# Prologue and opening of a two-layer kernel in a new order, with four subtractions of the last group moved to GpSimd

**Profiler page.** The page is one execution under the profiler, slowest core; times in us unless marked ns, Lnnn a source line. Parts: engine busy times, 40 slices in busy tenths (PEclk is TensorE's granted clock), DMA queues, the critical chain, the costliest instruction groups (busy, mean ns, idle before and its releaser), DMA issues.

```text
span 810.6 us, 13787 instructions
## 1 busy us (share of the span) xinstructions
PE 798.7 (99%) x5076; PEld 651.1 (80%) x5076; DVE 488.3 (60%) x817; ACT 374.4 (46%) x813; POOL 468.7 (58%) x408
## 2 busy tenths in 40 slices
PE   8999999999999999999999999999999999999998
PEld 6899987777877787788767888878888877888886
DVE  5676554444645554448876775784785687454443
ACT  3664543543543433454576343644533455434342
POOL 4534475665756845534768649876264893643533
PEclk8999999999999999999999999999999999999999
DMA  8733425535445344035033442224442342254302
GB/s 270 248 104 110 132 78 194 179 113 182 138 150 198 96 167 167 11 117 195 1 117 117 161 181 107 98 97 145 157 168 97 118 169 104 98 175 155 138 1 78
DMA packets 55427, 108.05 MB, mean 133 GB/s; under 512 B 4896, under 2 KB 40800, under 8 KB 55360
## 3 DMA queue, kind: packets, MB, share of 16 engines
q1 hardware_dynamic: 48352, 86.68, 31.4%
q10 hardware_dynamic: 7008, 20.50, 6.9%
HBM read 85.53 MB, written 20.45 MB: 131 GB/s over the span
## 4 chain that ended last, share of the span: by engine, by line
PE 82%; POOL 7%; issue 4%; DVE 3%; ACT 2%; DMA 1%; SPq 1%; POOLq 0%; DVEq 0%; ACTq 0%
PE h_b L947 8%; PE h_b L949 8%; PE h_b L948 8%; PE h_b L817 6%; PE h2y_b L817 6%; PE h_b L818 5%; PE h_b L819 5%; PE h2y_b L818 5%; PE h2y_b L819 5%; PE y_b L817 3%; PE y_b L818 3%; PE y_b L819 3%; PE at_b L780 3%; PE at_b L803 3%; PE at_b L817 2%
## 5 line engine op out<-in xcount | busy, mean ns | idle before, releaser
L817 PE MATMUL h_b<-xh,Wh 128*128 128x512 f32 (+1 forms) x246 | 92.2, 375 | 0.4 <-DVE Wl L1461 0.3
L703 POOL TENSOR_TENSOR hl<-x,hh 128x512 fp32r<-128x512 f32 x46 | 61.9, 1346 | 50.0 <-ACT hh L1271 50.0
L818 PE MATMUL h_b<-xl,Wh 128*128 128x512 f32 (+1 forms) x246 | 89.1, 362 | 0.0
L819 PE MATMUL h_b<-xh,Wl 128*128 128x512 f32 (+1 forms) x246 | 88.7, 361 | 0.0
L947 PE MATMUL h_b<-XRh,Wh 128*128 128x512 f32 x200 | 78.7, 394 | 2.5 <-DVE XRl L1586 1.4
L949 PE MATMUL h_b<-XRh,Wl 128*128 128x512 f32 x200 | 77.9, 390 | 0.0
L948 PE MATMUL h_b<-XRl,Wh 128*128 128x512 f32 x200 | 77.9, 389 | 0.0
L1406 DVE COPY_PREDICATED A<-mask,at_b 128x512 f32<-128x512 uint32 x46 | 34.2, 743 | 69.2 <-issue 47.8
L1027 ACT ACTIVATE A<-ident,cur 128x128 f32<-128x128 f32 x192 | 61.2, 392 | 18.1 <-DVE cur L1390 17.1
L551 POOL TENSOR_TENSOR rd<-rbuf,PR 112x256 f32<-112x256 f32 x47 | 42.0, 893 | 42.8 <-PE at_b L811 31.6
L817 PEld LDWEIGHTS h_b<-xh,Wh 128*128 128x128 f32 x246 | 46.3, 188 | 9.5 <-issue 1.6
(11 more groups left out here) (304 smaller groups left out, 2224.1 us busy)
## 6 DMA issues: line engine op xcount, KB each, us to landing
Wh<-mix_hi_dram SPq DMA_DIRECT2D x24, 960.0 KB, 4.7
Wl<-mix_lo_dram SPq DMA_DIRECT2D x24, 960.0 KB, 6.8
mix_hi_dram<-whi ACTq DMA_DIRECT2D x8, 960.0 KB, 4.5
kbuf<-in_kT SPq DMA_DIRECT2D x24, 256.0 KB, 3.7
rbuf<-in_rT SPq DMA_DIRECT2D x24, 256.0 KB, 4.1
knbuf<-in_k SPq DMA_DIRECT2D x24, 192.0 KB, 2.6
vbuf<-in_v SPq DMA_DIRECT2D x24, 192.0 KB, 4.9
x<-in_wA SPq DMA_DIRECT2D x6, 768.0 KB, 8.5
```

What stands on the lines that cost most here:

```text
L703: nc.gpsimd.tensor_tensor(slots_l[k % 3], tile(2 * u + 1, RESULTS[j][0]), slots_h[k % 3].bitcast(F32), ALU.subtract).then_inc(prod_lo, 1)
L817: nc.tensor.matmul(bank[:, 0:n], hi, xhi, start=first, stop=False)
L818: nc.tensor.matmul(bank[:, 0:n], hi, xlo, start=False, stop=False)
L819: return nc.tensor.matmul(bank[:, 0:n], lo, xhi, start=False, stop=last)
```

**Timings so far.**

- median of 3 runs: 815.85 us
- the profiled execution: time: 812.35 us
- the profiled execution: span: 810.6 us
- TensorE (PE) busy: 798.7 us, 99%
- VectorE (DVE) busy: 488.3 us, 60%
- ScalarE (ACT) busy: 374.4 us, 46%
- GpSimd (POOL) busy: 468.7 us, 58%
- share of PE in the chain that ended last: 82%
- DMA, first two slices of 20.3 us: 270 and 248 GB/s
- granted TensorE clock: 0.8 of full speed in the first slice, 0.9 or more in all others

**Task.**

```python
# attention by a decayed state: B=4, H=8, S=768, D=48
for t in range(S):
    cur = einsum('bhd,bhe->bhde', u * k[t], v[t])
    y[t] = einsum('bhd,bhde->bhe', r[t], state + cur)
    state = w * state + einsum('bhd,bhe->bhde', k[t], v[t])
x = y as (3072 tokens, 384)
# layer 1, d_ff = 768
h = maximum(maximum(x @ w1, x @ w2), x @ w3)
x = h @ w_out
# layer 2, d_ff = 1536
xn = x / sqrt(mean(x * x, axis=-1) + 1e-6) * rms_g
g, val = xn @ w_gate, xn @ w_val
out = (g * sigmoid(g) * val) @ w_out2
```

**Modification.** Prologue: VectorE makes `PKw` and `prep(1)` ahead of `first_current(1)`, which follows `place_scores(0)`; TensorE does the transposes and `scores(1)` ahead of `sum_first(1)`; ScalarE copies `PKn` after the first diagonal; `diagonal(3)`, `(4)` and `(5)` and `place_scores(4)` change places; GpSimd takes `prep_r(2)` and `scale_k(1)` earlier; SyncE issues the load of weight block 2 after its `move_p3`, not ahead of it. The 18 warming matmuls are split 13 and 5 instead of 16 and 2. Last group: GpSimd makes the low parts of the maxima of blocks 0 to 3, its sums of tokens follow these, and the squares of block 4 follow the sums; VectorE's normalisations move by a place or two. Opening: the Silu table is loaded after the first snapshots. In half-unit 1 one low product goes from GpSimd to VectorE.

```diff
--- before.py
+++ after.py
@@ -175,6 +175,7 @@
 FIRST_HI = {"p3": (13, 14)}
 FIRST_LO = {"p15": (10,)}
 LATE = 11
+POOL_LOWS = 4
 NORM_AT = [(2, x) for x in ("p3", "p7", "p14")] + [(i, x) for i in (3, 4) for x in ("p15", "p6", "p3", "p7", "p14")] + [(5, "p15")]
 
 
@@ -460,8 +461,8 @@
             load_chunk(2)
             sp.dma_start(urow[:], u.partition_broadcast(P)).then_inc(u_loaded, 16)
             load_wA(1)
+            move_p3(sp, 0, HOLES[:3])
             load_wA(2)
-            move_p3(sp, 0, HOLES[:3])
             load_chunk(3)
             load_wA(3)
             load_chunk(4)
@@ -567,10 +568,10 @@
             pool.wait_ge(tables, 1)
             pool.wait_ge(r_prepped, 1)
             prep_r(1)
+            prep_r(2)
             scale_k(0)
-            prep_r(2)
+            scale_k(1)
             prep_r(3)
-            scale_k(1)
             pool.wait_ge(u_loaded, 16)
             current(SIZES[0])
             def sum_mixes(n):
@@ -707,14 +708,20 @@
                 pool.wait_ge(ss_hi, b + 1)
                 nc.gpsimd.tensor_tensor(ssl, rms[:, b % 4, :], ssh.bitcast(F32), ALU.subtract).then_inc(ss_lo, 1)
 
-            for b in range(4):
+            def hidden_lo(f):
+
+                pool.wait_ge(h_hi, F1 * (NG - 1) + f)
+                pool.wait_ge(h_lo, F1 * (NG - 1) + f - 1)
+                nc.gpsimd.tensor_tensor(hl[:, f % 2, :], hB[:, f % 2, :], hh[:, f % 2, :].bitcast(F32), ALU.subtract).then_inc(h_lo, 1)
+
+            for b in range(POOL_LOWS):
                 add_squares(b, 0)
                 add_squares(b, 1)
-            token_sum(0, "p15")
+                hidden_lo(b)
+            for op in SUM_OPS[0]:
+                token_sum(0, op)
             add_squares(4, 0)
             add_squares(4, 1)
-            for op in SUM_OPS[0][1:]:
-                token_sum(0, op)
             for name in OPENING[LATE:]:
                 low_tokens(0, name)
             sum_low(NG2 - 2)
@@ -749,7 +756,8 @@
                     if i == 7 and not last:
                         token_sum(s + 1, "p4")
                     product(n, 1)
-                    product_low(u, 0)
+                    if n > 1:
+                        product_low(u, 0)
                     if i == 5 and not last:
                         token_sum(s + 1, "p15")
                     product(n, 2)
@@ -910,18 +918,18 @@
                     nc.tensor.matmul(bank, onesr[:], onesr[:, None, :].broadcast_to([P, 4, P]), start=True, stop=True)
 
             pe.wait_ge(onesr_ready, 1)
-            keep_warm(h2y_b[:, 0], 16)
+            keep_warm(h2y_b[:, 0], 13)
             pe.wait_ge(ublock_loaded, 16)
             sum_first(0)
-            keep_warm(h2y_b[:, 0], 2)
+            keep_warm(h2y_b[:, 0], 5)
             scores(0, FIRST[0], 3)
-            sum_first(1)
             pe.wait_ge(consts_ready, 2)
             pe.wait_ge(pkw_ready, 1)
             for p in range(NPAIR):
                 last = nc.tensor.transpose(y_b[2][:, p * P:p * P + R], PKw[0:R, p // 2, p % 2, :], ident[0:R, 0:R])
             last.then_inc(transposed, 1)
             scores(1, FIRST[1], 3)
+            sum_first(1)
             for q in range(Q0):
                 if 2 <= q + 1 < Q0:
                     scores(q + 1, FIRST[(q + 1) % 3], 3)
@@ -1102,9 +1110,6 @@
                         for c in range(KC):
                             x_high(g + 1, c)
                     copy_w1(g, f)
-                    if g == 0 and f == 0:
-                        diagonal(Q0)
-                        diagonal(Q0 + 1)
                     if g == 0 and f + 1 < F1:
                         wA_high((f + 2) % F1)
                     if tail is not None:
@@ -1198,17 +1203,20 @@
             act.wait_ge(consts_ready, 1)
             take_current(0)
             diagonal(0)
-            diagonal(1)
-            take_current(1)
             act.wait_ge(transposed, 1)
             nc.scalar.copy(PKn[:, :, 0:R], y_b[2][:, :].rearrange("t (p e) -> t p e", p=NPAIR)[:, :, 0:R]
                            ).then_inc(pkn_ready, 1)
+            diagonal(1)
+            take_current(1)
             diagonal(2)
-            diagonal(3)
             for q in range(Q0):
                 take_y(q, FIRST[q % 3])
+                if q == 0:
+                    diagonal(3)
                 if q == Q0 - 2:
                     move_p3(act, 0, HOLES[3:])
+            diagonal(Q0)
+            diagonal(Q0 + 1)
             for c in range(KC):
                 x_high(0, c)
             wA_high(1)
@@ -1255,7 +1263,6 @@
                     if f == 5:
                         for name in OPENING[11:13]:
                             high_tokens(0, name)
-                        load_silu()
 
             group(NG - 1, tail)
 
@@ -1357,6 +1364,7 @@
                         for c in range(KC):
                             square(NG2 - 1, c)
                     if n == 0 and name == "p1":
+                        load_silu()
                         sum_high(NG2 - 2)
                     if n == 1 and name == "p1":
                         sum_high(NG2 - 1)
@@ -1439,8 +1447,12 @@
                     nc.vector.tensor_tensor(hB[:, f % 2, 0:t], h_b[2][:, 0:t], hB[:, f % 2, 0:t], ALU.max).then_inc(max2, 1)
 
             def hidden_lo(g, f):
+                if g == NG - 1 and f < POOL_LOWS:
+                    return
                 t = SIZES[g] * C
                 dve.wait_ge(h_hi, F1 * g + f)
+                if g == NG - 1:
+                    dve.wait_ge(h_lo, F1 * g + f - 1)
                 nc.vector.tensor_tensor(hl[:, f % 2, 0:t], hB[:, f % 2, 0:t], hh[:, f % 2, 0:t].bitcast(F32),
                                         ALU.subtract).then_inc(h_lo, 1)
 
@@ -1476,8 +1488,6 @@
                                 hidden_lo(g, f)
                             if tail is not None:
                                 tail(f, "w3")
-                        if g == 0 and (f, part) == (0, "w1"):
-                            place_scores(Q0, at_b)
                         if (f, part) in work:
                             slot_work(work[f, part])
                             if part == "out":
@@ -1530,14 +1540,14 @@
 
             prep(0)
             nc.vector.tensor_tensor(rd[0:R, 0], rbuf[0:R, 0, own(0), :], PR[0:R, own(0), :], ALU.mult).then_inc(r_prepped, 1)
-            dve.wait_ge(onesr_ready, 1)
-            first_current(1)
             nc.vector.tensor_tensor(PKw, PK[:, :, :].rearrange("p (h m) c -> p h m c", h=2),
                                     pw[:, 7, :].rearrange("p (h m) -> p h m", h=2)[:, :, :, None].broadcast_to([P, 2, 2, C]),
                                     ALU.mult).then_inc(pkw_ready, 1)
             prep(1)
+            dve.wait_ge(onesr_ready, 1)
             dve.wait_ge(consts_ready, 2)
             place_scores(0, FIRST[0], 3)
+            first_current(1)
             prep(2)
             place_scores(1, FIRST[1], 3)
             prep(3)
@@ -1546,9 +1556,10 @@
                     place_scores(q + 1, FIRST[(q + 1) % 3], 3)
                 sum_state(q, FIRST[q % 3])
             prep(Q0)
-            x_low(0)
             sum_current(SIZES[0])
             prep(Q0 + 1)
+            place_scores(Q0, at_b)
+            x_low(0)
             for g in range(NG - 1):
                 group(g)
 
@@ -1589,8 +1600,8 @@
                 if part == "w2":
                     if f == 1:
                         sum_low(1)
-                    if f in (2, 3):
-                        normalise(f - 2)
+                    if f == 2:
+                        reciprocal_rms(1)
                     if f == 4:
                         for name in OPENING[2:4]:
                             low_tokens(0, name)
@@ -1602,12 +1613,14 @@
                     if f in (2, 3):
                         sum_low(f)
                     if f == 2:
-                        reciprocal_rms(1)
+                        normalise(0)
                     if f == 5:
                         low_tokens(0, OPENING[6])
                 if part == "out":
                     if f == 1:
                         reciprocal_rms(0)
+                    if f == 2:
+                        normalise(1)
                     if f == 3:
                         for name in OPENING[:2]:
                             low_tokens(0, name)
@@ -1665,6 +1678,14 @@
                     dve.wait_ge(taken["p12"], n + 1)
                     nc.vector.tensor_tensor(a, bank, a, ALU.subtract).then_inc(taken[name], 1)
 
+            def product_low(k):
+
+                u, j = divmod(k, 6)
+                dve.wait_ge(prod_hi, k + 1)
+                wait(dve, prod_lo, k)
+                nc.vector.tensor_tensor(slots_l[k % 3], tile(2 * u + 1, RESULTS[j][0]), slots_h[k % 3].bitcast(F32),
+                                        ALU.subtract).then_inc(prod_lo, 1)
+
             def norm_step(s, step):
 
                 b = 2 * s + 2
@@ -1679,14 +1700,12 @@
                     read(n, name)
```

(8 more changed lines are left out.)

**Predicted.** TensorE is busy 99% of the span, so only its prologue waits and slow clock, and short waits opening layer 2, can be won. 815.85 less 2 to 2.5 gives about 813.5 us, range 809.5 to 817.5.

**Effect.** The kernel needs nearly the same time, 0.45% more.

The changed kernel took 817.58 us (median of 20 runs, 814.59 to 821.47) against 814.52 us of the kernel before (median of 20, 809.91 to 816.57): a ratio of 1.0045, 95% interval 1.0029 to 1.0061, so about 3 us slower.

What follows compares the result with a forecast made beforehand.

Steps and rivals of the forecast that it cites:

- The prologue: Start of the kernel: the new order takes PKw ahead of a wait and leaves fewer gaps, ending some 3.5 us earlier.
- the copy of the scaled keys' factors: Prologue: the copy of PKn, at 12.24 us before, comes at about 10.5, 1.7 us earlier.
- the values of chunk 3: Prologue: issued earlier but behind weight block 2, they come 1 to 2.5 us earlier; layer 1 shifts by about 2 us.
- The clock: Prologue: with fewer gaps TensorE's clock should stay up for the other steps, worth 1.5 to 2 us more.
- The last group: Last group of layer 1: token sums start about 2.5 to 3 us later, paid back by moved squares and fewer VectorE subtractions.
- the opening: Opening of layer 2: it gains or loses under 1 us.
- the squares that were to pay back: Last group: squares placed behind the sums, with four subtractions less on VectorE, pay back the sums' 2.5 to 3 us.
- The path to slower: Clock falls again, chunk 3 lands later, late sums hold the opening by 3 us: about 819 us; slower by over 0.5%: 0.10.

Runs made afterwards that it cites:

- four other kernels with the same prologue: The changed kernel with last group and opening put back (811.34 us), three sums ahead of the fourth low part (813.32), normalisations put back (812.63), or both latter edits (810.44).

**Why the prediction was wrong.**

**The main cause.** The prediction summed to a gain of 2 to 2.5 us; the kernel came out about 3 us slower. That this is still within 0.5%, which the prediction thought likeliest, is luck: a gain of about 1.6 us in the prologue hides part of a loss of about 5.3 behind it. The loss comes from two new orders in the last group of layer 1, which lie on one chain. VectorE ran its six normalisations in a row ahead of the fourth block's maxima, and GpSimd put its sums of tokens behind the low part of that same block. The second sum started at 391.14 us and not at 385.57, and TensorE lost 3.83 us between the last group and the third half-unit of layer 2. With both orders undone, and the four subtractions left on GpSimd, these 3.83 us turned into a gain of 1.26, and the kernel took 810.44 us where the kernel before took 812.43 on the same chip. Each undone alone gave back less than half of these 5.1 us: 2.1 us of TensorE's time with three sums ahead of the low part (813.32 us), 2.3 with the normalisations in their old places (812.63 us).

**The prologue: right in mechanism, a little smaller than forecast.** The prediction had the copy of the scaled keys' factors 1.7 us earlier (it was 1.31), the prologue some 3.5 us shorter (the first scores of layer 1 came 2.44 us earlier), and part of that given back to the values of chunk 3, which it put 1 to 2.5 us earlier, with layer 1 shifted by about 2. In the changed kernel GpSimd could use them 0.98 us earlier, and TensorE's lead in layer 1 was 1.14. In four other kernels with the same prologue they came 0.58 to 3.16 us earlier, and the lead was within 0.2 us of that each time (0.74 to 3.24): so the lead follows the landing. With the new prologue alone the kernel was 0.2% faster (0.07 to 0.33%), about 1.6 us.

**The clock: half right.** The prediction had it stay up. In the changed kernel the granted clock was 0.93 of full speed in the first 24 us (0.79 before): 16 score matmuls still took 1.13 us at 14.41, after TensorE had been idle for 0.50 us at 11.49 and had run eight products of two columns, but 0.67 from 16.72 on, where before they took 1.13 at 17.35. Full speed is the higher of its two levels, 2.4 GHz; the lower is 1.2. In two of the other kernels with the same prologue the granted clock was 1.00 in these 24 us.

**The last group: the step that failed.** The prediction had the sums of tokens 2.5 to 3 us late, with this paid back by four subtractions less on VectorE and by the squares moved behind the sums, and the opening within 1 us. The second sum, whose start of 385.57 the prediction took for that of all, was 5.57 us late (5.3 us against TensorE's own position), and nothing was paid back. Three terms were missed. First, the prediction took the high part of the fourth block at its old time, 386.12; the change had also moved the normalisations, and six of them, 6.12 us, stood in a row ahead of that block's maxima, where the kernel before had three, 2.26 us; so it came at 387.49. Second, the first sum, which had been made at 377.00 in a free moment, now stood behind the low part too: 1.25 us of low part, which the prediction counted, and 1.70 of that sum, which it did not, came between the high part and the second sum. 1.37 later, 1.25 and 1.70 make 4.3 of the 5.57; the rest is that the old start, the end of a normalisation at 385.49, lay 1.25 ahead of the end of the high part. So 1.37 and 1.70, 3.1 us, are what the forecast of the sums left out. Third, the squares that were to pay back cost TensorE a wait of 0.80 us in their new place, as the next paragraph tells.

**Why lateness there costs.** The prediction let late sums reach TensorE only at the opening of layer 2, as a hold there, and gave them no other path. ScalarE, though, casts them in program order ahead of the copy that frees a bank for TensorE. It waited 1.99, 0.64 and 1.07 us for the first three; the copy moved from 389.30 to 394.69, and the maxima and low parts of the last two blocks with it. TensorE then waited 0.39, 0.52 and 1.51 us in its rows at 395, 405 and 408 us (the last of these was 0.47 in the kernel before). The wait of 0.80 us at 410 is not due to this lateness. It is for VectorE's last low part, which started at 408.36 and took 1.83 us, where the kernel before took 0.69, while the squares of block 4, put behind the sums, ran on GpSimd from 406.48 to 409.65. With three sums put ahead of the fourth low part the copy came at 389.61, nearly its old time, and a wait of 0.80 us was there all the same. With the normalisations put back as well the low part took 0.69 us, though the squares ran beside it, and this wait was gone.

**The path to slower.** The prediction's strongest way to slower named the late sums with a hold of 3 us, together with a fallen clock and a late chunk 3. The sums alone came true, with 3.8 us.

**What contention there was.** The Trainium skill's page "SBUF — State Buffer", section "SBUF: two separate sides", says that a VectorE instruction with two SBUF inputs and a GpSimd instruction that reads SBUF share one pair of ports as an exclusive lock, held for a whole instruction. The traces agree: six normalisations took 4.13 us in two groups with GpSimd at rest, 6.12 beside two squares' additions, and 7.17 with a token sum beside them as well. But this contention was not new. In VectorE's timeline of the kernel before, both groups of three begin beside additions of squares and take 6.04 us together:

```profile
373.14 3.78 DVE L1570 SCALAR_TENSOR_TENSOR x<-x,gcol,tail_f 128x512 f32<-128x512 f32 x3
...
383.23 2.26 DVE L1570 SCALAR_TENSOR_TENSOR x<-x,gcol,tail_f 128x512 f32<-128x512 f32 x3
```

What the change added is their place: all six now stand ahead of the fourth block's maxima.

**What stays open.** Of the 7.1 us between the two profiled executions, 1.45 were lost near 205 us, where GpSimd's combination of layer 2's weights waited for its load, and 2.9 in layer 2. The first begins 26 us earlier, with one instruction in VectorE's timeline:

```profile
179.47 5.81 DVE L1456 TENSOR_TENSOR hl<-hB,hh 128x512 fp32r<-128x512 f32 x1 [0.68 <-ACT hh L1013]
```

In the kernel before it took 1.19 us. GpSimd was at work on the previous combination beside it in both. ScalarE, which waits for VectorE, issued its stores late and behind them the load for the next combination, 3.39 us later (195.93 against 192.54), and GpSimd started 2.37 us later (200.54 against 198.17). Of the four other kernels with this prologue, two have the same instruction at 5.81 and 5.86 us and lose 1.22 and 1.06 us at the same place; the other two have it at 1.19 and 1.20 us and lose nothing there. Of the 2.9 us in layer 2, 1.9 go to one more such instruction, told in the last section; two of the other four kernels hardly lose anything in layer 2. The medians of the changed kernel and of the one before differ by 3.1 us only. The part behind the prologue costs 0.65% by the ratios, 5.3 us, and 3.83 in the named stretch; whether the rest is systematic the intervals, 0.16 and 0.13% each way, do not tell. The moved squares, the later Silu table and the moved low product were not put back one at a time.

**What to carry to other kernels.**

Work moved to an engine with time to spare is judged by its place in that engine's order: ask what stands behind it, and whether what it waits for comes later than what the next instruction waits for. A product that TensorE needs only much later is no slack if another engine takes it, in order, ahead of something that TensorE needs now. Two edits that each look harmless may lie on one chain, so follow the first instruction that both touch through every engine before adding up gains.

**What was not expected of the hardware.**

One VectorE instruction, 0.69 us at the same place in the kernel before, took 3.16 us in layer 2 of the changed kernel. Timelines of VectorE and of GpSimd:

```profile
638.59 3.16 DVE L1649 TENSOR_TENSOR hB<-hA,hB 128x512 f32<-128x512 f32 x1 [0.89 <-ACT hA L1312]
```

```profile
637.41 1.30 POOL L704 TENSOR_TENSOR Wl<-x,Wh 128x512 fp32r<-128x512 f32 x1
638.66 1.30 POOL L645 TENSOR_TENSOR XRl_sum<-x 128x512 f32<-128x512 f32 x1
639.91 1.29 POOL L657 TENSOR_TENSOR xt<-x 128x512 f32<-128x512 f32 x1
641.37 1.51 POOL L662 TENSOR_TENSOR xt<-xt,x 128x512 f32<-128x512 f32 x1 [0.17 <-POOL xt L657]
```

It started while GpSimd was at work, ended only after GpSimd's first pause (0.17 us, from 641.20), and GpSimd's next instruction took 1.51 us in place of 1.30. So here VectorE did not get its turn between three instructions of GpSimd that follow each other without a pause; TensorE waited 1.72 us for what followed. The 5.81 us at 179.47, told above, look the same: that instruction ended only after a pause of 0.07 us from 184.74, and GpSimd's next one took 1.36 us, where it took 1.02 in a kernel without this loss.

It is no rule, though. The same two instructions met in the kernel before (timelines of VectorE and of GpSimd), and there VectorE got its turn, with GpSimd's next instruction at 1.76 in place of 1.30 us:

```profile
634.38 0.69 DVE L1636 TENSOR_TENSOR hB<-hA,hB 128x512 f32<-128x512 f32 x1 [0.90 <-ACT hA L1305]
```

```profile
634.48 1.76 POOL L644 TENSOR_TENSOR XRl_sum<-x 128x512 f32<-128x512 f32 x1
```

VectorE's instruction is put 0.10 us ahead of GpSimd's next one there, and 0.07 in the changed kernel; what decides is not shown. Such meetings may be part of why runs of one kernel differ by several microseconds; that is not shown.
